# Part of the expert weights converted during the expert stage instead of the attention stage

**Trace summary.** The page is one execution under the profiler, slowest core; times in us unless marked ns, Lnnn a source line. Parts: engine busy times, 40 slices in busy tenths (PEclk is TensorE's granted clock), DMA queues, the critical chain, the costliest instruction groups (busy, mean ns, idle before and its releaser), DMA issues.

```text
span 1070.9 us, 33266 instructions
## 1 busy us (share of the span) xinstructions
PE 911.5 (85%) x14555; PEld 650.3 (61%) x14555; DVE 490.3 (46%) x1022; ACT 319.6 (30%) x560; POOL 62.4 (6%) x78
## 2 busy tenths in 40 slices
PE   4277778777777639999999999699999999999998
PEld 4176667666666628777777788344645546465564
DVE  3997777777774161222222222366243351623400
ACT  1213232233333212322332222355243241513300
POOL 1000000000000011101110100410000100000000
PEclk9976555566566559999999999899999999999999
DMA  9858878686759655878886570310010100000000
GB/s 211 207 160 228 250 204 250 179 251 179 224 169 282 197 185 192 318 288 289 315 310 202 207 251 24 96 30 1 19 41 8 52 1 23 8 16 15 8 23 30
DMA packets 121808, 159.17 MB, mean 149 GB/s; under 512 B 36976, under 2 KB 96368, under 8 KB 121280
## 3 DMA queue, kind: packets, MB, share of 16 engines
q1 hardware_dynamic: 86560, 129.12, 38.5%
q10 hardware_dynamic: 31584, 17.11, 5.9%
q0 software_dynamic: 3520, 10.82, 3.6%
HBM read 163.49 MB, written 40.70 MB: 191 GB/s over the span
## 4 chain that ended last, share of the span: by engine, by line
PE 71%; DVE 9%; DMA 8%; issue 7%; SPq 3%; ACT 2%; ACTq 0%; POOL 0%; DVEq 0%
PE bank L537 18%; PE s_bank L552 12%; PE s_bank L506 10%; PE bank L495 7%; PE bank L552 6%; DMA W<-w_parts 4%; PE bank L373 3%; PE bank L361 2%; PE s_bank L395 2%; PE bank L429 2%; PE bank L406 2%; PE bank L410 2%; PE bank L384 2%; DVE prod L799 2%; DVE T_inst L802 2%
## 5 line engine op out<-in xcount | busy, mean ns | idle before, releaser
L537 PE MATMUL bank<-xT,WI 128*128 128x512 f16 x864 | 189.8, 381 | 1.1 <-DVE xT L1006 1.1
L537 PEld LDWEIGHTS bank<-xT,WI 128*128 128x128 f16 x864 | 83.7, 98 | 104.7 <-DVE g L1015 4.6
L506 PE MATMUL s_bank<-W,hT 128*128 128x384 f16 x744 | 126.0, 326 | 10.3 <-DVE hT L989 8.6
L495 PE MATMUL bank<-xsT,W 128*128 128x128 f16 x2232 | 131.3, 220 | 2.6 <-issue 2.2
L495 PEld LDWEIGHTS bank<-xsT,W 128*128 128x128 f16 x2232 | 128.5, 99 | 3.8 <-issue 2.6
L552 PE MATMUL s_bank<-WO,gT 128*128 128x384 f16 x768 | 126.9, 326 | 0.0
L506 PEld LDWEIGHTS s_bank<-W,hT 128*128 128x128 f16 x744 | 71.1, 98 | 56.2 <-issue 8.9
L552 PEld LDWEIGHTS s_bank<-WO,gT 128*128 128x128 f16 x768 | 75.1, 98 | 49.0
L1017 DVE TENSOR_TENSOR gT<-g,gT 128x512 f16<-128x512 f32 x96 | 66.4, 692 | 65.7 <-ACT gT L717 65.7
L717 ACT CAST gT<-g 128x512 f16<-128x512 f32 x96 | 59.3, 618 | 83.2 <-DVE g L1015 83.2
L1015 DVE TENSOR_TENSOR g<-bank,sig 128x512 f32<-128x512 f32 x96 | 65.6, 683 | 32.6 <-ACT sig L713 32.6
(11 more groups left out here) (134 smaller groups left out, 869.2 us busy)
## 6 DMA issues: line engine op xcount, KB each, us to landing
W<-w_parts SPq DMA_DIRECT2D x248, 384.0 KB
stage<-in_w SPq DMA_DIRECT2D x128, 192.0 KB, 3.8
w_parts<-parts SPq DMA_DIRECT2D x128, 192.0 KB, 3.5
KQ<-in_kq SPq DMA_DIRECT2D x48, 192.0 KB, 5.6
KV<-in_kv SPq DMA_DIRECT2D x24, 384.0 KB, 6.0
y_sorted<-ys ACTq DMA_DIRECT2D x31, 192.0 KB, 4.4
x_rows<-Y_sb ACTq DMA_DIRECT2D x96, 48.0 KB, 3.6
x_homes<-x_rows SPq DMA_DIRECT2D x24, 192.0 KB, 4.5
```

Source lines behind the costliest of these rows:

```text
L495: m = pe.matmul(b[:, f_ * P:(f_ + 1) * P], w1h(j % NW, pw)[:, kd, fi * P:(fi + 1) * P], xsT[:, j % 2, px, kd * P:(kd + 1) * P], start=(kd ...
L506: m = pe.matmul(b[:, 0:DM], hT[:, j % 2, ph, fi * P:(fi + 1) * P], w2h(j % NW, pw)[:, fi, :], start=(fi == 0 and t == 0), stop=(fi == KF - ...
L537: m = pe.matmul(bank[2 + t % 3][:], wi(pw)[:, kd, fi * P:(fi + 1) * P], xT[:, n % 2, px, kd], start=(kd == 0 and i == 0), stop=(kd == KD - ...
```

**Starting point.**

- median of 3 runs: 1066.19 us (1064.74 to 1071.72)
- the profiled execution: 1072.64 us, span 1070.9 us
- TensorE busy (PE): 911.5 us, 85% of the span
- VectorE (DVE), ScalarE (ACT) busy: 490.3 us, 319.6 us
- moved by DMA: 159.17 MB, mean 149 GB/s
- mean granted TensorE clock: 0.864 of full speed

**Task.**

```python
for t in range(S):                                   # attention: a delta rule with a state per head
    kt, vt, bt = (k_n[:, :, t], v[:, :, t], beta[:, :, t, None])
    y[:, :, t] = np.einsum('bhd,bhde->bhe', q[:, :, t], state)
    v_old = np.einsum('bhde,bhd->bhe', state, kt)
    state = state + bt[:, :, :, None] * np.einsum('bhd,bhe->bhde', kt, vt - v_old)
x = y.transpose(0, 2, 1, 3).reshape(B * S, H * D)
logits = x @ w_gate                                  # experts: the best of 8 for each token
expert_idx = np.argmax(logits, axis=1)               # gate_w = softmax probability of that expert
out[mask] = gate_w[mask, None] * (np.maximum(x[mask] @ w1[e], 0.0) @ w2[e])
h = x @ w_in                                         # last feed-forward, on the experts' output
return (h * (1.0 / (1.0 + np.exp(-h)))) @ w_out
```

**Change tried.** Experts 0 to 4 keep their conversion in the attention: 20 pieces, one per chunk in chunks 0 to 19. The 12 pieces of experts 5 to 7 are handled by new functions (load_late, split_late, store_late) with two buffers: two are loaded and split before slot 0, two more in each of slots 0 to 4, and ScalarE issues their loads and stores inside the slots; loads of W wait for the late stores that they may read. A threshold of -1 gives every expert at least one slot, so that slot j never needs an expert beyond min(j, 7). The splits of the last feed-forward's weights begin six slots later. The three operations that make the gate values move behind the making of the token list. The order of heads on the partitions changes (the host lays the inputs out accordingly), so that the store of Y writes strips of 384 bytes instead of 192.

```diff
...
     HW = KD * F
     PC = HW // 2
     HPC = PC // 2
-    NP = 4 * E
+    EA = 5
+    NP = 4 * EA
+    NL = 4 * (E - EA)
+    LB = 2
     NST = 4
     NS = 4
     NW = 2
...
             hT = sbm("hT", [P, 2, 2, KF * P], F16)
             ys = sbm("ys", [P, 2, DM])
             f_stage = sbm("f_stage", [P, PW])
+            l_stage = sbm("l_stage", [P, LB, PC])
+            l_parts = sbm("l_parts", [P, LB, 2, PC], F16)
         xg = sb("xg", [P, 2, BT, DM])
...
         cut = [0]
         for c in range(NC):
-            cut.append(cut[-1] + (2 if c >= NC - IB or c in range(IB, NC - IB, IB) else 1))
+            cut.append(min(cut[-1] + 1, NP))
         low_pieces = lambda c: range(cut[c], cut[c + 1])
         high_pieces = lambda c: range(max(cut[c + 1], NST), cut[c + 2]) if c + 1 < NC else range(0)
         all_parts = lambda b: 16 * NS * len(range(b, NP, NST))
+
+
+        LATE_FIRST, LATE = 2, NL // 2
+        late_in = lambda j: range(LATE_FIRST + 2 * j, min(LATE_FIRST + 2 * j + 2, NL))
+
+        late_of = lambda j, b: len(range(b, 4 * max(min(j, E - 1) + 1 - EA, 0), LB))
         rows = lambda j: slice(j * C, j * C + C)
...
         gram_bank, ks_bank, u_bank, y_bank = bank[0:2], bank[2], bank[3], bank[4]
         turn_bank = bank[5]
         kq_rows = kq.rearrange("c r d m -> r d c m")
-        x_v = x_dram.rearrange("(s b) m -> s (b m)", b=B).rearrange("s (g j d) -> j s g d", j=HQ, d=D)
+        x_v = x_dram.rearrange("(s b) (j e) -> j s b e", b=B, j=HQ)
         w16_v = w16_dram.rearrange("(e p) h s m -> e h p s m", p=P)
         w16_e = w16_dram.rearrange("(e p) h s m -> p e h (s m)", p=P)
         w1h = lambda sl, part: W16[:, sl, 0, part].rearrange("p (k f) -> p k f", k=KD)
...
             def load_weights(j, layer):
+                for b in range(LB if layer == 0 else 0):
+                    if late_of(j, b):
+                        sp.wait_ge(late_store[b], 16 * late_of(j, b))
                 if j >= NW:
                     if layer == 0:
                         sp.wait_ge(l1_mm, 2 * (j - NW) + 2)
...
             def store_y(c):
                 act.wait_ge(y_out, c + 1)
                 for j in range(HQ):
-                    act.dma_start(x_v[j, c * C:(c + 1) * C], Y_sb[rows(j), c % 2]).then_inc(x_store[c % 2], 16)
+                    act.dma_start(x_v[j, c * C:(c + 1) * C], Y_sb[rows(j), c % 2].rearrange("t (b g) d -> t b (g d)", b=B)).then_inc(x_store[c % 2], 16)
             def convert(i, h):
                 span = slice(h * HPC, (h + 1) * HPC)
...
                     act.wait_ge(l1_mm, 2 * (j - 2) + 2)
                 act.mul(xsT[:, j % 2, 0], bank[j % 2][:, 0:DM], SX).then_inc(xs_hi, 1)
+            def load_late(i):
+                if i >= LB:
+                    act.wait_ge(late_lo, i - LB + 1)
+                e_, layer, begin = w_piece(NP + i)
+                act.dma_start(l_stage[:, i % LB], (w1, w2)[layer][e_, :, begin:begin + PC]).then_inc(late_load[i % LB], 16)
+
+            def split_late(i):
+                act.wait_ge(late_load[i % LB], 16 * (i // LB + 1))
+                if i >= LB:
+                    act.wait_ge(late_store[i % LB], 16 * (i // LB))
+                act.mul(l_parts[:, i % LB, 0], l_stage[:, i % LB], SW).then_inc(late_hi, 1)
+
+            def store_late(i):
+                act.wait_ge(late_lo, i + 1)
+                e_, layer, begin = w_piece(NP + i)
+                act.dma_start(w16_v[e_, layer][:, :, begin:begin + PC], l_parts[:, i % LB]).then_inc(late_store[i % LB], 16)
+                if i + LB < NL:
+                    load_late(i + LB)
+
             act.wait_ge(x_store[0], 16 * HQ * (NC // 2))
             act.wait_ge(x_store[1], 16 * HQ * (NC // 2))
             for i in range(NST):
                 act.wait_ge(parts_store[i], all_parts(i))
             act.wait_ge(l_copied, 2)
-            load_piece(0)
+            for i in range(LB):
+                load_late(i)
             act.wait_ge(rt_dve, 4)
             act.activation(expd[:], shifted[:], ACT.Exp).then_inc(exp_done, 1)
+            for i in range(LATE_FIRST):
+                split_late(i)
             cast_x(0)
             for j in range(SLOTS):
                 if j + 1 < SLOTS:
...
                     act.wait_ge(l1_mm, 2 * j + h + 1)
                     if j >= 2 and h == 0:
                         act.wait_ge(l2_mm, j - 1)
+                    if h == 0:
+                        for i in late_in(j - 1) if j else range(LATE_FIRST):
+                            store_late(i)
                     act.activation(hT[:, j % 2, 0, h * 512:(h + 1) * 512], bank[2 + h + 2 * (j % 2)][:], ACT.Relu).then_inc(h_hi, 1)
+                for i in late_in(j):
+                    split_late(i)
                 act.wait_ge(l2_mm, j + 1)
                 if j >= 2:
                     act.wait_ge(ys_store[j % 2], 16 * (j // 2))
                 act.mul(ys[:, j % 2], bank[6 + j % 2][:, 0:DM], 1.0 / (SX * SW * SW)).then_inc(y_hi, 1)
                 act.wait_ge(y_hi, j + 1)
                 act.dma_start(ys_dram[j * P:(j + 1) * P], ys[:, j % 2]).then_inc(ys_store[j % 2], 16)
-                if j % 3 == 2 and j // 3 < NFP:
-                    split_piece(j // 3)
-                if j % 3 == 0 and 0 < j // 3 < NFP:
-                    load_piece(j // 3)
+                if j >= LATE and (j - LATE) % 3 == 2 and (j - LATE) // 3 < NFP:
+                    split_piece((j - LATE) // 3)
+                if j >= LATE and (j - LATE) % 3 == 0 and (j - LATE) // 3 < NFP:
+                    load_piece((j - LATE) // 3)
             def cast_x(n, kd):
...
             for i in range(NST):
                 dve.wait_ge(parts_store[i], all_parts(i))
             dve.tensor_scalar(rev[:], iota[:, 0:E], -1.0, float(E), ALU.mult, ALU.add).then_inc(rt_dve, 1)
-            dve.tensor_scalar(thr[:], iota[:, 0:NT], float(P), None, ALU.mult).then_inc(rt_dve, 1)
+            dve.tensor_scalar(thr[:], iota[:, 0:NT], float(P), None, ALU.mult).then_inc(thr_made, 1)
+            dve.wait_ge(thr_made, 1)
+
+            dve.memset(thr[:, 0:1], -1.0).then_inc(rt_dve, 1)
             dve.wait_ge(logits_mm, NT)
             dve.tensor_copy(L[:, HL:].rearrange("p n e -> p (n e)"), turn_bank[:, DM:DM + (NT - HL) * E]).then_inc(l_copied, 1)
             dve.wait_ge(l_copied, 2)
...
-            dve.wait_ge(exp_done, 1)
-            dve.tensor_reduce(gate[:], expd[:], AX_X, ALU.add).then_inc(rt_dve, 1)
-            dve.wait_ge(rt_dve, 8)
-            dve.tensor_scalar(gate[:], gate[:], 1e-9, None, ALU.add).then_inc(rt_dve, 1)
-            dve.wait_ge(rt_dve, 9)
-            dve.reciprocal(gate[:], gate[:]).then_inc(gate_ready, 1)
...
+            dve.wait_ge(rt_dve, 32)
             dve.scalar_tensor_tensor(out=token_i[:], in0=slot_e[:], scalar=float(P), in1=bank[2][:, SLOTS:2 * SLOTS],
                                      op0=ALU.mult, op1=ALU.add).then_inc(token_ready, 1)
+
+
+            dve.wait_ge(exp_done, 1)
+            dve.tensor_reduce(gate[:], expd[:], AX_X, ALU.add).then_inc(gate_step, 1)
+            dve.wait_ge(gate_step, 1)
+            dve.tensor_scalar(gate[:], gate[:], 1e-9, None, ALU.add).then_inc(gate_step, 1)
+            dve.wait_ge(gate_step, 2)
+            dve.reciprocal(gate[:], gate[:]).then_inc(gate_ready, 1)
...
...
                 dve.scalar_tensor_tensor(out=dst[:, 1, at:at + n], in0=f_stage[:, 0:n], scalar=SFW, in1=dst[:, 0, at:at + n],
                                          op0=ALU.mult, op1=ALU.subtract).then_inc(f_lo, 1)
+            def split_late(i):
+                dve.wait_ge(late_hi, i + 1)
+                dve.scalar_tensor_tensor(out=l_parts[:, i % LB, 1], in0=l_stage[:, i % LB], scalar=SW, in1=l_parts[:, i % LB, 0],
+                                         op0=ALU.mult, op1=ALU.subtract).then_inc(late_lo, 1)
+
+            for i in range(LATE_FIRST):
+                split_late(i)
             cast_x(0)
             for j in range(SLOTS):
                 if j + 1 < SLOTS:
...
                     dve.wait_ge(h_hi, 2 * j + h + 1)
                     dve.scalar_tensor_tensor(out=hT[:, j % 2, 1, span], in0=bank[2 + h + 2 * (j % 2)][:], scalar=0.0, in1=hT[:, j % 2, 0, span],
                                              op0=ALU.max, op1=ALU.subtract).then_inc(h_lo, 1)
-                if j % 3 == 2 and j // 3 < NFP:
-                    split_piece(j // 3)
+                for i in late_in(j):
+                    split_late(i)
+                if j >= LATE and (j - LATE) % 3 == 2 and (j - LATE) // 3 < NFP:
+                    split_piece((j - LATE) // 3)
             def scale_block(n):
...
     G, NC, IB = B * H // HQ, S // C, P // (B * H)
-    heads = lambda a: a.reshape(B, H // HQ, HQ // 2, 2, NC, C, D)
-    turned = lambda a: heads(a).transpose(4, 3, 6, 2, 0, 1, 5).reshape(NC, 2, D, 2, G, C)
-    straight = lambda a: heads(a).transpose(2, 3, 5, 4, 0, 1, 6).reshape(P, NC, G, D)
+    heads = lambda a: a.reshape(B, HQ // 2, 2, H // HQ, NC, C, D)
```

(52 more changed lines are left out.)

**Effect.** Change in run time: +3.0%.

The change makes the kernel slower: 1100.4 us (median of 4 runs, 1094.3 to 1109.9) against 1066.9 us, a ratio of 1.0304 (95% interval 1.0265 to 1.0342). The profiled execution of the changed kernel is its fastest, 1094.3 us with a span of 1092.5 us.

A forecast was written before the change was run, and what follows sets the result against it. The prediction put the attention's chain of waits on TensorE, 21.7% of it issue gaps taken to lengthen with DMA load, and had the slots pay: 1066 - 20 + 30 = 1076 us, range 1045 to 1098.

The forecast's parts named there:

- The sum for the attention: Attention and routing: gaps and tail shrink as 12 pieces and half of Y's packets leave, -20 us in all.
- the slots' term: Slots 0 to 4: two late pieces each make about 14 us a slot, five times +6, so +30 us.
- the 8 us: Slots 0 to 4: storing and loading two pieces, 3.1 MB, takes 8 us at 393 GB/s, beside the refills of W.
- instead of 6: Slots 0 to 4: each grows by 6 us, from 8.25 us to about 14 us.
- The attention's -20: Attention and routing: about 10 us of gaps in the middle, and about 10 us from the last four chunks with their tail.
- TensorE's gaps shrink with the packets: Attention: gaps inside rows of equal matmuls, some 60 us over 280 us, lengthen with DMA load; a fifth goes in the middle.
- The gates: The move of the operations making the gate values saves under 1 us.
- The strongest way to the other side: Attention's gaps halve, saving 35 us; late pieces fit beside slots for 15 us; ends at 1046 us; faster by over 1%: 0.25.

**Why the direction was right and the size was not.**

The forecast was a slower kernel, 1076 us as 1066 less 20 in the attention plus 30 in the slots, in a range of 1045 to 1098. It came out at 1100 us. The sum for the attention came out, the slots' term was too small.

**The main cause.** The slots, with the routing ahead of them, grew by 47.6 us (310.3 to 357.9), and 43.0 us of that are the late pieces: with their loads, splits and stores taken out, the slots fell to 314.9 us and the kernel to 0.987 of the time before. The mechanism, as the forecast had it, is ScalarE's order: it stands at the late splits for 45.6 us in slots 0 to 4, and the casts that TensorE's second layer needs stand behind them. Spreading the same pieces one to a slot took that wait away and lowered the time from 1.0304 to 1.0105 of the kernel before.

**Why +30 was +47.6.** The forecast gave each of slots 0 to 4 about 14 us instead of 8.25: 8 us for 3.1 MB at 393 GB/s, then the engines' splits and casts one after the other. Measured, slot 0's output came 11.7 us later after the attention than before (60.2 against 48.5 us), and slots 1 to 5 took 13.2, 17.3, 19.0, 14.4 and 9.6 us from output to output. The step that failed is the 8 us: it gave the late pieces the whole rate of the DMA engines and put the loads of W that run beside them at nothing.

- Where no such loads ran, the price was right. Beside slots 1 and 4 SyncE's queue moved no more than 0.06 MB while the late pieces were under way; their loads landed in 7.6 and 8.2 us (median of the two), and the slots took 13.2 and 14.4 us. Beside slots 0, 2 and 3 (from 376 to 394, 409 to 425 and 426 to 444 us) it moved 2.7, 1.9 and 3.8 MB, the late loads landed in 14.0, 10.4 and 13.2 us, and the slots cost 11.7, 9.0 and 10.8 us more than before instead of 6. That is 13.5 of the missing 17.6 us. This is read from the trace; no run took the loads of W away by themselves. The Trainium skill ("DMA: Bandwidth & Descriptors", on queues, rings and completion order) says that each DMA engine takes turns between the queues that have work; the trace agrees: loads from ScalarE's queue land late in the slots in which SyncE's queue loads W, and in slots 0 and 3 all queues together stay at 386 to 419 GB/s. The Trainium skill, in that page's section on bandwidth, puts the fabric's ceiling at 435 GB/s; the fullest stretch of 2.45 us in these slots showed 428.
- Fewer bytes do not remove it. With the late transfers cut to an eighth the slots lost 23.9 us and 19.1 us of late cost remained: ScalarE still waited 12.7 us for the small loads, and one slot took 16.5 us, as two loads of 96 KB needed 9.0 us to land beside 4.0 MB of W. The rest of the 19.1 us goes with the splits (1.48 us on ScalarE, then 1.76 us on VectorE) and 22 DMA issues, most of 0.4 to 1.1 us, in the queue that also makes hT; no run parts these two.
- 4.6 us stayed with the late work taken out. In that run slots 8 and 9 took 11.4 and 12.1 us, where the refill of W for the third expert meets the load of f_stage, which the change moved there; this was read from the trace and not tried by itself. In the profiled run of the change slot 8 took 14.7 us, with 3.8 us before its first layer and that layer at 6.7 us instead of 4.2 (from 487 to 492 us the granted clock was 0.55).

**The attention's -20.** The size came out, in part by luck. Five executions with this attention reached the last chunk's U at 334.9, 346.8, 344.0, 339.4 and 347.3 us, mean 342.5, against 361.5 in one execution of the kernel before, so -19. (Executions differ by 12 us, and the profiled one of the change is the luckiest; with the mean, 1092.5 would be 1100. The profiled one of the kernel before, 1072.6 us, lies 5.8 us above its median. The times agree with -19: without late work the kernel took 0.987 of the time before, some 14 us less, with 4.6 us lost in the slots.) By place, chunks 16 to 23 gave 13.3 us on the mean, where 10 were forecast, and chunks 3 to 16 only 4.9, where 10 were forecast; these 4.9 are within the scatter (174.6 to 182.7 us with this attention, 183.5 before, 189.0 with the strips of Y alone doubled). The reason was only partly right. The forecast let TensorE's gaps shrink with the packets. The gaps from chunk 3 on went from 59.1 us to between 49.6 and 51.7, so they gave some 8 us, and with strips of 384 bytes alone, 12,288 packets fewer, they did not shrink (62.9 us) and the time did not move (0.9997). Two terms that the forecast did not have made up for it. 4 us were TensorE's waits for x_homes (4.3 us before, 0 to 1.0 after), whose loads stood behind the stores of weights in SyncE's queue. Some 6 us were shorter matmuls, nearly all from chunk 16 on: the same 2304 matmuls took 62.8 us there at a mean granted clock of 0.58 before, and in the profiled execution of the change 52.4 us at 0.74 (the two lines are from before and after):

```profile
275.31:361.49 86.18, 62.76 (x2304) 56.14 (x2304) 53.19 (x114) 30.97 (x52) 0.00 (x0) 0.58 0.76 221
...
264.26:334.87 70.61, 52.38 (x2304) 46.85 (x2304) 38.18 (x97) 18.97 (x36) 0.00 (x0) 0.74 0.35 95
```

The other four executions with this attention showed 58.0 to 61.4 us at 0.59 to 0.66. So the clock granted differs between executions of the same attention, and with it a part of the gain; why it rose was not tried.

**The gates** were to save under 1 us. From the last logits to slot 0's first layer it took 22.65 us before and 22.90 after: nothing.

**The strongest way to the other side** had the attention's gaps shrink by half, for 35 us (half of its own 60 us of gaps is 30), and the late pieces fit beside the slots for 15 us. The gaps gave some 8 us. The late pieces cost 43.0 us in the slots as the change places them, and 26.4 us even one to a slot (341.3 less 314.9).

**What to carry to other kernels.**

Work moved into a stage is priced at what that stage leaves free for it: taking 9.4 MB of loads and as much of stores out of the attention saved some 19 us there, and they cost the slots 43, because each slot waited for them in a ring on ScalarE, and the loads of W beside them already filled the DMA engines for stretches. An in-order engine that feeds the critical engine must not wait for a transfer that it issued in the same step; a whole step between issue and use took nine tenths of that wait away, without changing a byte, and the time from 1.0304 to 1.0105 of the kernel before; the refills of W then came late instead (16.8 us of TensorE's waits against 0.3). One profiled execution is one draw of the granted clock: take a stage's length from several executions before a difference of 10 us is given a reason.

**What the runs showed of the hardware.**

Doubling the strips of Y from 192 to 384 bytes took 12,288 small packets away and moved neither the time (0.9997, 0.9964 to 1.0029) nor TensorE's gaps in the attention (59.1 and 62.9 us). And the gaps answer little to the DMA load here: from chunk 16 on the load fell from 221 GB/s to between 84 and 95, and the gaps there from 15.2 us (12.5 with the doubled strips alone, at 227 GB/s) to between 9.1 and 13.8; from chunk 3 on they shrank by 8 of 59 us.

A load of 768 KB from ScalarE's queue landed in 5.3 us (median of two) with nothing from SyncE's queue and no stores beside it, in 7.6 us with the late stores beside it, and in 10.4 to 14.0 us with 1.9 to 3.8 MB from SyncE's queue as well; two loads of 96 KB took 9.0 us beside 4.0 MB from that queue.
